# Attention, experts and feed-forward on one core: three passes of 768 tokens in place of two of 1,152

### What does this kernel compute?

```python
attn = softmax(q @ k.T / 8 + bias, causal, window 128)        # 4 x 8 heads, 576 tokens, 64 wide
x = (attn @ v) as 2304 x 512
P = exp(x @ w_gate - max)                                      # 2304 x 8
for _ in range(8):
    P /= P.sum(1, keepdims=True) + 1e-09
    P /= P.sum(0, keepdims=True) + 1e-09
    P *= N / E
out = sum over e of P[:, e:e+1] * (relu(x @ w1[e]) @ w2[e])     # 512 -> 1024 -> 512
h = out @ w_in                                                 # 512 -> 2048
result = max(0.01 * h, h) @ w_out                              # 2048 -> 512
```

### What does the change do?

Three passes of 768 tokens take the place of two of 1,152; a granule is one unit, of 384 tokens of each half. The third pass takes its halves from two batches at a time. The six down tiles of the unit before stand in four places of the unit (1, 1, 2, 2). The casts of the weights' high parts move from GpSimd to ScalarE, the sums for the next granule follow on the low parts of this one, the tokens' operands lie in eight slots that turn by one with each pass, and the first unit's operands are all made by GpSimd.

```diff
-    TG = N // 2
-    NU = (256, 320)
+    PASSES = 3
+    TG = N // PASSES
+    NU = TG // 2
...
-            def split_up(n, s):
+            def sum_up(n):
                 pool.wait_ge(up_ready, 16 * (n + 1))
+                pool.wait_ge(up_split, 2 * n)
                 ...                                      # the four sums of quarters
-                g.tensor_copy(up_hi[s][:, :], stage_up[:, FG:]).then_inc(w_step, 1)
-                for n, op in enumerate(TAKEN):
-                    last = g.tensor_tensor(up_lo[s][:, part], raw(op), up_hi[s][:, part], ALU.subtract)
+            def low_up(n, s):
+                for half, ops in enumerate(((B11, B21, B22), (T1, T2, T3, T4))):
+                    pool.wait_ge(up_cast, 2 * (n - 2) + half + 1)
+                    for op in ops:
+                        last = g.tensor_tensor(up_lo[s][:, part], raw(op), up_hi[s][:, part], ALU.subtract)
+                    last.then_inc(up_split, 1)
...
             for n in range(2, END):
-                up(n)
-                down(n)
+                low_up(n, n % 2)
+                if n > 2:
+                    low_down(n - 1, (n - 1) % 2)
+                if n + 1 < END:
+                    sum_up(n + 1)
...
# ScalarE
+            def cast_up_raw(k, s):
+                act.wait_ge(up_ready, 16 * (k + 2))
+                a.activation(up_hi[1 - s][:, 0:3 * FG], stage_up[:, FG:4 * FG], ACT.Copy).then_inc(up_cast, 1)
+            def cast_up_sums(k, s):
+                act.wait_ge(up_sum, k)
+                a.activation(up_hi[1 - s][:, 3 * FG:], stage_up[:, 4 * FG:], ACT.Copy).then_inc(up_cast, 1)
+            def cast_down(k, s):
+                act.wait_ge(down_ready, 16 * (k + 1))
+                act.wait_ge(y_done, TILES * (k - 1))
+                a.activation(down_hi[s][:, :], stage_down[:, :], ACT.Copy).then_inc(down_cast, 1)
...
+            def unit(k, s):
+                early_copies(k, s)          # t1, cast_up_raw, t5, cast_up_sums
+                act.wait_ge(c11_done, k + 1)
+                relu(0, 0, s, b_b)
+                copy_u2(k, s)
+                cast_down(k, s)
+                act.wait_ge(c22_done, k + 1)
+                relu(1, 1, s, b_c[1 - s])
+                act.wait_ge(c12_done, k + 1)
+                relu(1, 0, s, b_c[s])
+                act.wait_ge(a_done, 4 * k + 4)
+                relu(0, 1, s, b_a[s])
...
# TensorE, one unit
-                product(c_bank, u, s, S1, T1, True).then_inc(c_done, 1)
-                if four:
-                    tile(0)
-                product(b_b, u, s, A12, B21, True).then_inc(b_done, 1)
-                product(a_bank, u, s, S2, T2, False).then_inc(a_done, 1)
-                if not four:
-                    tile(0)
-                tile(1)
-                product(c_bank, u, s, S4, B22, False).then_inc(c_done, 1)
-                product(a_bank, u, s, S3, T3, False).then_inc(a_done, 1)
-                tile(2)
-                if not four:
-                    tile(3)
-                    if u == 0:
-                        tile(4)
-                product(a_bank, u, s, A22, T4, False).then_inc(a_done, 1)
+                product(c_bank, s, phase, S1, T1, True).then_inc(c_done, 1)
+                tiles(0, 1)
+                product(b_b, s, phase, A12, B21, True).then_inc(b_done, 1)
+                product(a_bank, s, phase, S2, T2, False).then_inc(a_done, 1)
+                tiles(1, 2)
+                product(c_bank, s, phase, S4, B22, False).then_inc(c_done, 1)
+                product(a_bank, s, phase, S3, T3, False).then_inc(a_done, 1)
+                tiles(2, 4)
+                product(a_bank, s, phase, A22, T4, False).then_inc(a_done, 1)
+                tiles(4, 6)
```

More of the change, by code:

```diff
@@ L61, in place @@
             return t
[L63 to L75, removed]
+        x_hi = place("x_hi", SLOTS_X * 2 * NU, f32r)
+        x_lo_at = at[0]
+        x_lo = place("x_lo", SLOTS_X * 2 * NU, f32r)
+        x_raw = place("x_raw", KD * N)
+        acc_at = at[0]
+        acc = tuple(place(f"acc{n}", TILES * D) for n in range(2))
+        t1, t5, u2 = (place(n, NU) for n in ("t1", "t5", "u2"))
+        t_end = at[0]
         up_hi, up_lo, down_hi, down_lo = [], [], [], []
@@ L118, in attention_moe_ffn @@
         rel = place("rel", 2 * P)
[L119 to L128, removed]
+        sc1 = place("sc1", SLOTS * 512)
+        assert at[0] <= t_end
+        at[0] = acc_at
+        lt_sb = [place(f"lt_sb{n}", LU[1]) for n in range(2)]
+        assert at[0] <= acc_at + NH * BIASW * 4
         at[0] = hs_at
@@ L220, in x2_tiles, with token_parts @@
-        def x2_tiles(n, u):
-            for group, begin in enumerate((G1 + 1, F0 + 1)):
-                first = 2 * (2 * (n - begin) + u)
+        def token_parts(g, tile):
+            half, j = tile // HALF_TILES, tile % HALF_TILES
+            if g < 2:
+                return [(2 * g + half, j * P, P, 0)]
+            if j == 0:
+                return [(2 * half, NU, P, 0)]
+            if j == 1:
+                return [(2 * half, NU + P, TAIL, 0), (2 * half + 1, NU, TAIL, TAIL)]
+            return [(2 * half + 1, NU + TAIL, P, 0)]
@@ L224, in x2_tiles, with parts_before, phase_of @@
+        def parts_before(g):
+            return sum(len(token_parts(p, tile)) for p in range(g) for tile in range(TILES))
+        def phase_of(k):
+            return max(p for p in range(2 * PASSES) if STARTS[p] <= k)
+        def x2_tiles(n):
+            for g in range(PASSES):
+                first = 2 * (n - STARTS[g + 1] - 1)
                 if 0 <= first < TILES:
-                    return tuple(group * TILES + t for t in (first, first + 1) if t < TILES)
+                    return (g * TILES + first, g * TILES + first + 1)
@@ L330, in store @@
             def store(g, tile):
[L331 to L344, removed]
@@ new lines, in loads @@
+            def loads(m):
+                late, now = x2_tiles(m - 1), x2_tiles(m)
+                if late:
+                    send_x2(late[1])
+                if m + 2 < END:
+                    next_up(m + 2, source_of(m + 2))
+                if late:
+                    fetch_x2(late[1])
+                if now:
+                    send_x2(now[0])
+                if m + 1 < END:
+                    next_down(m + 1, source_of(m + 1))
+                if now:
+                    fetch_x2(now[0])
@@ new lines, in steady @@
+            def steady(first, ends, start):
+                with sp.Fori(first, ends) as m:
+                    next_up(m + 2, m + 2 - start)
+                    next_down(m + 1, m + 1 - start)
+            next_up(2, 2)
+            for m in range(1, 2):
+                loads(m)
+            for p in range(PASSES):
+                steady(STARTS[p] + (6 if p else 2), STARTS[p + 1] - 2, STARTS[p])
+                for m in range(STARTS[p + 1] - 2, STARTS[p + 1] + 6):
+                    loads(m)
@@ new lines, in casts, with no_up @@
+            def casts(k, point):
+                if isinstance(k, int) and point == 4 and k + 2 in STARTS:
+                    cast_x(phase_of(k + 2), A11)
+                if isinstance(k, int) and point < 4 and k + 1 in STARTS:
+                    for op in ((S1,), (A12,), (S2, S4), (S3, A22))[point]:
+                        cast_x(phase_of(k + 1), op)
+            def no_up(k):
+                return isinstance(k, int) and not 1 <= k < END - 1
+            def cast_up_raw(k, s):
+                if no_up(k):
+                    return
+                act.wait_ge(up_ready, 16 * (k + 2))
+                a.activation(up_hi[1 - s][:, 0:3 * FG], stage_up[:, FG:4 * FG], ACT.Copy).then_inc(up_cast, 1)
@@ L808, in _, with settled @@
-            turn(G1, unit, unit)
-            with act.Fori(G1 + 4, F0 - 1) as n:
-                for u in range(2):
-                    unit(2 * n + u, u)
-            turn(F0, unit, leaky_unit)
-            with act.Fori(F0 + 4, F1 - 1) as n:
-                for u in range(2):
-                    leaky_unit(2 * n + u, u)
-            turn(F1, leaky_unit, leaky_unit)
-            with act.Fori(F1 + 4, END) as n:
-                for u in range(2):
-                    leaky_unit(2 * n + u, u)
+            def settled(first, ends):
+                with act.Fori(first // 2, ends // 2) as j:
+                    for s in range(2):
+                        unit(2 * j + s, s)
@@ new lines, in _ @@
+            for k in range(SETTLED + 1):
+                unit(k, k % 2)
+                if k == 1:
+                    act.wait_ge(neg_done, 1)
+                    a.activation(gate[:, :], gate[:, :], ACT.Exp, bias=neg_gmax[:, 0:1]).then_inc(gate_exp, 1)
+                if k == 6:
+                    scale_first(range(HALF_TILES))
+                if k == 7:
+                    scale_first(range(HALF_TILES, TILES))
+            settled(SETTLED + 1, STARTS[1] - 2)
+            for p in range(1, PASSES):
+                for k in range(STARTS[p] - 2, STARTS[p] + 2):
```

(97 more changed lines are left out.)

884 lines of the change are left out of this document (369 added, 515 removed).

### What does the profiler show before the change?

One profiled execution on the slowest core, in us unless ns is written; L12 is line 12 of the kernel. 1 busy time (PEld: TensorE's weight loads), 2 busy tenths in 40 slices (PEclk: granted clock), 3 DMA queues, 4 the chain that ended last, 5 costly groups with the idle time before them and its releaser, 6 DMA issues.

```text
span 2013.3 us, 36484 instructions
## 1 busy us (share of the span) xinstructions
PE 2000.2 (99%) x12576; PEld 1791.6 (89%) x12576; DVE 1229.7 (61%) x2764; ACT 625.2 (31%) x1678; POOL 1166.4 (58%) x1453
## 2 busy tenths in 40 slices
PE   8999999999999999999999999999999999999999
PEld 6788899999999999989999999999999998998998
DVE  9977856555555555566555555555555576667666
ACT  8962232222222222232222222222222243334332
POOL 4435555555566555585555666665555576667551
PEclk9999999999999999999999999999999999999999
DMA  5411111111111111115111111111111115111211
GB/s 183 130 47 53 43 47 48 43 42 42 42 52 45 48 42 42 42 48 130 56 51 42 42 42 42 52 42 52 42 42 42 42 48 136 58 44 59 73 42 48
DMA packets 79895, 113.88 MB, mean 57 GB/s; under 512 B 44352, under 2 KB 53056, under 8 KB 79808
## 3 DMA queue, kind: packets, MB, share of 16 engines
q1 hardware_dynamic: 79808, 112.76, 18.2%
HBM read 103.30 MB, written 9.44 MB: 56 GB/s over the span
## 4 chain that ended last, share of the span: by engine, by line
PE 93%; DVE 5%; ACT 1%; issue 1%; POOL 0%; ACTq 0%; DVEq 0%; POOLq 0%
PE bank L1456 16%; PE bank L1457 16%; PE bank L1458 16%; PE bank L1372 15%; PE bank L1375 15%; PE bank L1374 15%; DVE sc L854 1%; DVE sc L839 1%; ACT sc L616 1%; DVE einv L850 0%; DVE acc L938 0%; DVE esum_eps L848 0%; PE bank L1329 0%; ACT pt_sb L630 0%; DVE row_sum L958 0%
## 5 line engine op out<-in xcount | busy, mean ns | idle before, releaser
L1372 PE MATMUL bank<-x_hi,up_hi 128*128 128x256 f32 (+1 forms) x2240 | 662.6, 296 | 1.0 <-ACT t L703 0.5
L1375 PE MATMUL bank<-x_hi,up_lo 128*128 128x256 f32 (+1 forms) x2240 | 663.0, 296 | 0.0
L1374 PE MATMUL bank<-x_lo,up_hi 128*128 128x256 f32 (+1 forms) x2240 | 662.6, 296 | 0.0
L1457 PE MATMUL bank<-down_lo,hs_hi 128*128 128x512 f32 x1440 | 564.7, 392 | 0.0
L1456 PE MATMUL bank<-down_hi,hs_hi 128*128 128x512 f32 x1440 | 564.6, 392 | 0.0
L1458 PE MATMUL bank<-down_hi,hs_lo 128*128 128x512 f32 x1440 | 560.2, 389 | 0.0
L949 DVE SCALAR_TENSOR_TENSOR acc<-bank,gate,acc 128x512 f32<-128x512 f32 x495 | 371.3, 750 | 165.3 <-PE bank L1458 161.7
L1372 PEld LDWEIGHTS bank<-x_hi,up_hi 128*128 128x128 f32 x2240 | 424.5, 189 | 18.9 <-DVE bank L1062 1.6
L1374 PEld LDWEIGHTS bank<-x_lo,up_hi 128*128 128x128 f32 x2240 | 424.4, 189 | 14.2
L1375 PEld LDWEIGHTS bank<-x_hi,up_lo 128*128 128x128 f32 x2240 | 424.4, 189 | 0.0
L443 POOL TENSOR_TENSOR up_lo<-stage_up,up_hi 128x256 fp32r<-128x256 f32 x546 | 384.2, 740 | 6.3
(11 more groups left out here) (130 smaller groups left out, 1777.5 us busy)
## 6 DMA issues: line engine op xcount, KB each, us to landing
stage_up<-w_up SPq DMA_DIRECT2D x80, 512.0 KB, 3.5
stage_down<-w_down SPq DMA_DIRECT2D x80, 512.0 KB, 3.5
qk<-qk SPq DMA_DIRECT2D x15, 576.0 KB, 3.7
v_nat<-v SPq DMA_DIRECT2D x16, 320.0 KB, 2.9
x_mem<-x_turned SPq DMA_DIRECT2D x72, 64.0 KB, 2.2
xr<-x_mem SPq DMA_DIRECT2D x16, 256.0 KB, 5.0
result<-acc SPq DMA_DIRECT2D x16, 256.0 KB, 2.6
xr<-x_mem SPq DMA_DIRECT2D x4, 128.0 KB, 3.8
```

Source lines behind the costliest of these rows:

```text
L1372: m.matmul(to[:, 0:n], up_hi[s][:, w], x_hi[u][:, x], start=first and c == 0, stop=False, skip_group_check=True)
L1374: m.matmul(to[:, 0:n], up_hi[s][:, w], x_lo[u][:, x], start=False, stop=False, skip_group_check=True)
L1375: last = m.matmul(to[:, 0:n], up_lo[s][:, w], x_hi[u][:, x], start=False, stop=c == 1, skip_group_check=True)
L1457: m.matmul(to[:, :], hs_hi[u][:, h], down_lo[s][:, w], start=False, stop=False)
```

### What were the times without the change?

| what | value |
|---|---|
| median of 3 runs | 2015.83 us (2015.62 to 2017.65) |
| span of the profiled execution | 2013.3 us |
| TensorE (PE) busy | 2000.2 us, 99% |
| weight loads (PEld) busy | 1791.6 us, 89% |
| VectorE (DVE) busy | 1229.7 us, 61% |
| ScalarE (ACT) busy | 625.2 us, 31% |
| GpSimd (POOL) busy | 1166.4 us, 58% |
| matmuls | 12,576 |
| chain that ended last | PE 93%, DVE 5%, ACT 1% |
| HBM read | 103.30 MB |

### What did the forecast say?

TensorE's gapless matmuls behind attention were taken as the bound: 18 us saved by fewer matmuls, 0 to 5 us lost at turns and first operands, perhaps 2 returned, giving 1,998 us, range 1,986 to 2,014.

### What happened to the run time?

The edit cost 0.94% of the run time.

The three-pass kernel took 2034.62 us (median of 4 runs, 2033.16 to 2038.37), the two-pass kernel beside it 2015.72. The ratio is 1.0094, with a 95% interval of 1.0077 to 1.0112: slower by 0.9%. Forecast were 1,998 us and a gain.

The account below looks back on a forecast made before the run.

Parts of the forecast that it names:

- the gain of fewer matmuls: TensorE behind attention: 1,680 matmuls go, 22 us by the fixed cost, nearer 14 by the rows' differences; 18 us taken.
- 0 to 5 us for five turns in place of three: Turns between passes, together with 384 instead of 256 tokens of first operands on GpSimd: may cost 0 to 5 us.
- VectorE's lighter work: End of attention: VectorE sheds the second unit's first operands, which may return 2 us.
- The 13 ns a matmul: TensorE behind attention: each matmul pays some 13 ns beyond its columns at 2.4 GHz; 1,680 fewer save 22 us.
- the differences between two lengths: TensorE's matmul times at 256, 320 and 512 columns: by the rows' own differences the saving is nearer 14 us.
- The four places of the down tiles: Each unit: with down tiles in four places, each copy, sum and low part is done before TensorE asks.
- GpSimd's 11 us: Weight preparation in a 15.5 us granule: four sums, seven low parts, four down low parts at 0.74, 11.1 us; fits.
- ScalarE's casts: Weight casts moved to ScalarE: about 3 us a granule, beside seven copies of about 0.5; fits.
- The rival that the prediction named: GpSimd's sums to ScalarE's casts and back miss each granule by 0.3 us: 36 us, 2,034 us; slower had chance 0.11.

### Why was the prediction wrong?

The main cause of the measured slowdown: at each of the five turns between passes TensorE waited for a low part of the tokens' operands that stood too late in VectorE's queue. The units at and near the turns took 18.3 us more than steady ones, against 1.9 in the two-pass kernel. With nothing changed but the place of these low parts the three-pass kernel took 2016.07 us in place of 2034.62, level with the two-pass kernel. That it was level, and not 18 us faster as forecast, has a second cause, in the steady part.

The forecast of 1,998 us missed by 36.6. By the starts of TensorE's matmuls in the two profiled executions the turns account for 16.4 of it, the gain of fewer matmuls for 13 (4.8 us found where 18 were counted), the later start of the first up product for 4.3 and the units with the shares' rounds for 3.0, less 0.8 elsewhere; the half microsecond that is left lies between the spans and the unprofiled times.

**The turns were priced by the engines' load and not by order.** The prediction allowed 0 to 5 us for five turns in place of three and for the first operands. VectorE had the time, but at the first turn the low part of the tokens' operand A22 (the one of a unit's last up product) stood behind two low parts of the hidden layer, began 0.4 us after TensorE was ready, and took 1.46 us, and TensorE stood until it was done. To each stop came, at some turns, a fall of the granted clock, for which the prediction had nothing: the same stop gave a unit of 17.69 us without it and 19.30 with it.

**The start.** The prediction counted VectorE's lighter work as up to 2 us won. The first up product came 4.3 us later, at 121.38 us: GpSimd's pieces had grown with the pass from 256 to 384 columns, two of them from 1.42 to 1.96 us, and reached into VectorE's scaling of the probabilities, whose operations took 407 ns in the mean in place of 357. With the pieces paced they took 348 and the start was 118.00 us.

**The gain of fewer matmuls was mis-sized in the steady part.** The 13 ns a matmul are right, and 22.4 us do go. But the prediction took the differences between two lengths and added them up as if a matmul's cost depended on its own length. In the unit of 384 and 512 columns 78 matmuls take 15.64 us and not 15.44. That is 24 us in 120 units, where the two-pass kernel pays 6.4, so 17.6 of the 22.4 us are lost again. That it lies in the lengths beside each other is shown: with every matmul at 384 columns the excess was 0.00, and with the work of all other engines cut to a fraction it stayed at 0.20. Why this pair costs more than 320 beside 512 (0.08) is open.

**The four places of the down tiles were counted as free.** They are a part of that excess. In the two-pass kernel alone they cost 5.5 us (2021.05 against 2015.59 beside it); in the three-pass kernel with its waits mended, two blocks in place of four took it from 2009.28 to 2005.34 us. The trace before showed this: its first granules, with the tiles in four places, take 23.60 us and its steady ones 23.52.

**What held.** GpSimd's 11 us and ScalarE's casts fit into the unit; no steady unit waited for weights. The rival that the prediction named, a handshake between GpSimd's sums and ScalarE's casts that misses by 0.3 us in each granule and ends at 2,034 us, hit the time by chance: no steady unit shows such a wait. The units with the shares' rounds, 3.0 us, weren't in the sum at all; with the shares' steps put behind VectorE's first sum of the hidden layer 2.5 us came back there.

With all three waits mended and the down tiles in one or two blocks the three-pass kernel took 2003.28 us (0.9936 of the two-pass kernel, 0.9922 to 0.9949), so the idea of the change is worth some 13 us once the order around it fits.

### What carries over to other kernels?

Cutting a loop into more passes multiplies its seams: before it is priced, follow each operand of the first unit of a pass to its place in its engine's queue and compare it with the moment when TensorE asks. Where the bottleneck has no gaps, take its cost from the starts of whole repeating units and not from single matmuls, and look whether the trace before already holds both forms of what is to change. An engine that works beside another has slots of a certain length, and pieces that grow with the tile size can outgrow them.

### What did the runs show of the hardware?

Back-to-back matmuls with a weight load each started 13.3 ns over columns / 2.4 GHz apart at 256, 320, 384 and 512 columns in long blocks, at a granted clock of 1.00. At 448 columns they started 20.0 ns over it (0.2067 us) and at 480 columns 16.7 (0.2167 us), so that 448 columns cost more for each column than 512. The Trainium skill (TensorE: Matmul & The Clock Gate, "Back-to-back issue gap") gives N / 2.4 GHz + 2.5 ns for an isolated matmul at the full clock, and about 131 ns a matmul at 512 columns for a stream of weight loads and matmuls; no run here shows either, and the measured 226.7 ns at 512 columns decide for this stream.

Beside that, a unit that mixes two lengths can take more than its matmuls: 0.20 us at 384 and 512 columns, 0.08 at 320 and 384, nothing at 256 and 384. The extra stands in the first matmuls behind a change of length. At 384 and 512 it did not depend on the other engines' work or on the transfers. A stop of TensorE of 1.8 to 2.5 us was followed by a stretch with the granted clock at 1.2 GHz at two of the five turns, at three in the run with the first operands paced, and cost 1.4 to 1.6 us each time.
